# Attention and experts on one core: the sums of second weights move behind the splits of first weights, and the last product is added and stored in two halves

## The edit

GpSimd makes the sums of second weights at the end of its turn, behind the two splits of first weights for period g + 2. ScalarE rounds them and VectorE takes their low parts in the middle of the period that follows, in every period alike; SyncE stores them behind the stores of the split weights. The wait of the load on `s_summed` is as before. Apart from that, the last product of all signals its first bank by itself, and it is added and stored bank by bank.

```diff
--- before.py
+++ after.py
@@ -332,6 +332,8 @@
         m_kept = sem("m_kept")
         folded = sem("folded")
         late_stored = sem("late_stored")
+        last_half = sem("last_half")
+        last_kept = sem("last_kept")
 
         X_PIECES = PAIRS * B
         LAST = PAIRS * STEPS
@@ -693,8 +695,6 @@
                         load_weights(g + 2)
                     else:
                         sp.dma_start(stage[:, 0, 4 * BLOCK:RAW], expert_w[0, :, 4 * BLOCK:RAW]).then_inc(w_in[0], 16)
-                if g > 0:
-                    store_sums(g)
                 sp.wait_ge(w_split, NW * (g + 1))
                 if g == 0:
                     store_first(0)
@@ -702,6 +702,8 @@
                 if g + 1 < PERIODS:
                     sp.wait_ge(w_split, NW * (g + 1) + 2)
                     store_first(g + 1)
+                if g > 0:
+                    store_sums(g)
                 if g == 11:
                     sp.wait_ge(weights_kept, 2)
                     turned = logits_t[:].rearrange("p b t -> p (b t)")
@@ -744,8 +746,14 @@
                 store_late(n, P2)
                 sp.wait_ge(folded, 7 * (pair - 1) + 6)
                 store_late(n, P5)
-                sp.wait_ge(m_kept, NP * n + 7)
-                store_late(n, P4)
+                if n == SLOTS - 1:
+                    rows = late_out[n // E, DM // 2:DM, 0:T].rearrange("(c p) t -> c p t", p=P)
+                    for half in range(2):
+                        sp.wait_ge(last_kept, half + 1)
+                        sp.dma_start(rows[half], kept_product(P4)[:, half]).then_inc(late_stored, 16)
+                else:
+                    sp.wait_ge(m_kept, NP * n + 7)
+                    store_late(n, P4)
 
             for n in range(SLOTS + 1):
                 for b in range(BEATS):
@@ -760,7 +768,7 @@
                         store_pair(E - 1)
             store_pair(SLOTS - 1)
             sp.wait_ge(out_stored, 32)
-            sp.wait_ge(late_stored, 16 * 4 * LATE_PAIRS)
+            sp.wait_ge(late_stored, 16 * (4 * LATE_PAIRS + 1))
 
 
         @block.tensor
@@ -1159,6 +1167,8 @@
                     pe.matmul(dst, hi, high, start=fp == 0, stop=False)
                     pe.matmul(dst, hi, low, start=False, stop=False)
                     mm = pe.matmul(dst, lo, high, start=False, stop=fp == FPAIRS - 1)
+                    if q == NP * SLOTS - 1 and fp == FPAIRS - 1 and c == 0:
+                        mm.then_inc(last_half, 1)
                 if fp == FPAIRS - 1:
                     mm.then_inc(l2_done, 1)
 
@@ -1418,8 +1428,6 @@
                     keep_logits()
                 if g > 0:
                     keep_first(g)
-                if g == 1:
-                    round_sums(1)
                 if g == TOTALS[-1][0] + 1:
                     for j in range(TJ // 2):
                         scale_first(j)
@@ -1444,6 +1452,8 @@
                 if g < 2:
                     round_weights(g + 1, 1)
                 round_hidden(g, 1)
+                if g > 0:
+                    round_sums(g)
                 if g < 2:
                     round_weights(g + 1, 2)
                 round_hidden(g, 2)
@@ -1455,8 +1465,6 @@
                         round_late(1, c)
                 if 0 < g < PERIODS - 2:
                     round_weights(g + 2, 0)
-                if 0 < g and not change:
-                    round_sums(g + 1)
                 if 0 < g < PERIODS - 2:
                     round_weights(g + 2, 1)
             round_sums(PERIODS)
@@ -1801,8 +1809,6 @@
                 change = g + 1 == PERIODS
                 if g > 0:
                     first_combine(g)
-                if g == 1:
-                    split_second(1)
                 if (g - 1, 4) in TOTALS:
                     split_hidden(g - 1, 3)
                 if g > 0:
@@ -1826,6 +1832,8 @@
                     sinkhorn_rows(0)
                 read_side(g, 0)
                 add_tile(g - 1, 0)
+                if g > 0:
+                    split_second(g)
                 split_hidden(g, 2)
                 read_side(g, 2)
                 add_tile(g - 1, 1)
@@ -1835,8 +1843,6 @@
                 for j in range(3, TJ):
                     read_side(g, j)
                     add_tile(g - 1, j)
-                    if j == 3 and 0 < g and not change:
-                        split_second(g + 1)
             for j in range(TJ):
                 if j > 0 and j + 1 < NP:
                     split_late(1, j + 1)
@@ -1938,6 +1944,17 @@
             def keep_product(n, m):
 
                 q, c = NP * n + m, TOTAL_OF[m]
+                if q == NP * SLOTS - 1:
+                    dve.wait_ge(m_kept, q - NP + 1)
+                    dve.wait_ge(folded, 7 * LATE_PAIRS)
+                    for half in range(2):
+                        if half == 0:
+                            dve.wait_ge(last_half, 1)
+                        else:
+                            dve.wait_ge(l2_done, q + 1)
+                        dve.tensor_tensor(kept_product(c)[:, half], kept_product(c)[:, half], l2_banks(q)[:, half],
+                                          ALU.add).then_inc(last_kept, 1)
+                    return
                 dve.wait_ge(l2_done, q + 1)
                 if n % E == 0:
                     if n > 0 and m == 1:
@@ -2166,10 +2183,10 @@
                     sum_weights(g + 2)
                 if g + 1 < PERIODS:
                     split_weights(g + 1, 2)
-                sum_second(g + 1)
                 if 0 < g < PERIODS - 2:
                     for i in range(2):
                         split_weights(g + 2, i)
+                sum_second(g + 1)
                 if 4 <= g < 4 + SUMS:
                     sum_late(1, g - 4)
             pool.wait_ge(done[P1], 2 * FPAIRS)
```

## The program it belongs to

```python
def reference(q, k, v, w1, b1, w2, moe_w_gate, moe_w1, moe_w2):
    # attention: B, H, S, D = 4, 8, 576, 64, with a bias made by a small network of the positions
    attn_out = attention(q, k, v, w1, b1, w2)
    x = attn_out.transpose(0, 2, 1, 3).reshape(B * S, H * D)      # 2304 x 512
    logits = x @ moe_w_gate                                       # 2304 x 8
    P = exp(logits - logits.max())
    for _ in range(8):                                            # balancing of rows and columns
        P /= P.sum(1, keepdims=True) + 1e-09
        P /= P.sum(0, keepdims=True) + 1e-09
        P *= N / E
    out = 0
    for e in range(8):                                            # F = 1024 hidden columns
        out += P[:, e:e + 1] * (maximum(x @ moe_w1[e], 0) @ moe_w2[e])
```

## Where the time went without the edit

| | |
|---|---|
| median of 3 runs | 1787.34 us |
| profiled execution, its own time | 1789.04 us |
| its span | 1787.2 us |
| TensorE (PE) busy | 1758.1 us, 98% |
| VectorE (DVE) busy | 1262.1 us, 71% |
| ScalarE (ACT) busy | 759.6 us, 43% |
| GpSimd (POOL) busy | 564.2 us, 32% |
| granted TensorE clock, mean | 0.997 |
| PE idle before its first-layer matmuls of the first pass (L976) | 15.2 us |

### Profiler output for the unedited kernel

The page is one execution under the profiler, slowest core; times in us unless marked ns, Lnnn a source line. Parts: engine busy times, 40 slices in busy tenths (PEclk is TensorE's granted clock), DMA queues, the critical chain, the costliest instruction groups (busy, mean ns, idle before and its releaser), DMA issues.

```text
span 1787.2 us, 29436 instructions
## 1 busy us (share of the span) xinstructions
PE 1758.1 (98%) x10544; PEld 1623.4 (91%) x10544; DVE 1262.1 (71%) x1974; ACT 759.6 (43%) x1274; POOL 564.2 (32%) x411
## 2 busy tenths in 40 slices
PE   8999999889999999999999999999999999999999
PEld 4677888688899999998999999999999999999998
DVE  9877777578766666665666666666777666676668
ACT  8878788433444444443223223223332232232322
POOL 0232346679899999993020000000000000000000
PEclk9999999999999999999999999999999999999999
DMA  7776663577788888886987877777778777777764
GB/s 238 211 183 165 162 168 78 218 272 280 284 304 308 304 302 304 303 315 229 333 273 255 271 253 255 267 256 261 258 256 305 256 249 271 255 265 256 255 217 177
DMA packets 192430, 450.05 MB, mean 252 GB/s; under 512 B 25888, under 2 KB 98096, under 8 KB 167728
## 3 DMA queue, kind: packets, MB, share of 16 engines
q1 hardware_dynamic: 192160, 448.29, 74.7%
q10 hardware_dynamic: 144, 0.09, 0.0%
HBM read 315.46 MB, written 132.85 MB: 251 GB/s over the span
## 4 chain that ended last, share of the span: by engine, by line
PE 89%; DVE 3%; POOL 3%; issue 1%; DMA 1%; ACT 0%; POOLq 0%; DVEq 0%
PE banks L1137 9%; PE banks L1139 9%; PE banks L1138 9%; PE banks L1159 9%; PE banks L1161 9%; PE banks L1160 9%; PE banks L892 5%; PE banks L1012 4%; PE banks L1011 4%; PE banks L1010 4%; PE banks L976 4%; PE banks L980 4%; PE banks L978 4%; PE banks L858 4%; PE banks L837 2%; PE banks L838 2%
## 5 line engine op out<-in xcount | busy, mean ns | idle before, releaser
L1137 PE MATMUL banks<-x_hi,w 128*128 128x384 f32 x896 | 299.6, 334 | 2.1 <-DMA w<-w_parts 2.1
L1159 PE MATMUL banks<-high,w 128*128 128x384 f32 x896 | 299.4, 334 | 0.4 <-DVE t_sum_r L1935 0.4
L1139 PE MATMUL banks<-x_hi,w 128*128 128x384 f32 x896 | 299.3, 334 | 0.0
L1161 PE MATMUL banks<-high,w 128*128 128x384 f32 x896 | 299.3, 334 | 0.0
L2083 POOL TENSOR_TENSOR w<-stage,w 128x1024 fp32r<-128x1024 f32 (+1 forms) x96 | 246.2, 2570 | 43.9 <-ACT w L1318 43.3
L1138 PE MATMUL banks<-x_r,w 128*128 128x384 f32 x704 | 235.2, 334 | 0.0
L1137 PEld LDWEIGHTS banks<-x_hi,w 128*128 128x128 f32 x896 | 168.2, 188 | 3.2 <-DMA w<-w_parts 3.1
L1159 PEld LDWEIGHTS banks<-high,w 128*128 128x128 f32 x896 | 168.1, 188 | 0.7 <-issue 0.7
L1161 PEld LDWEIGHTS banks<-high,w 128*128 128x128 f32 x896 | 168.2, 188 | 0.0
L1139 PEld LDWEIGHTS banks<-x_hi,w 128*128 128x128 f32 x896 | 168.1, 188 | 0.0
L976 PE MATMUL banks<-x_hi,w 128*128 128x384 f32 x448 | 153.0, 341 | 15.2 <-DVE col_sum L1729 5.7
(11 more groups left out here) (193 smaller groups left out, 3727.4 us busy)
## 6 DMA issues: line engine op xcount, KB each, us to landing
w<-w_parts SPq DMA_DIRECT2D x448, 256.0 KB, 4.1
w<-w_parts SPq DMA_DIRECT2D x112, 1024.0 KB, 5.9
w_parts<-w SPq DMA_DIRECT2D x32, 1792.0 KB, 7.5
stage<-in_expert_w SPq DMA_DIRECT2D x32, 1024.0 KB, 4.8
w_parts<-w SPq DMA_DIRECT2D x96, 256.0 KB, 4.4
raw<-in_qk SPq DMA_DIRECT2D x32, 576.0 KB, 6.6
w_parts<-w_sums_hi SPq DMA_DIRECT2D x32, 512.0 KB, 3.1
w_parts<-w_sums_r SPq DMA_DIRECT2D x32, 512.0 KB, 4.1
```

The costliest lines, as they stand in the source:

```text
L1137: pe.matmul(dst, hi[:, f], high[:, i, :], start=fresh and i == 0, stop=False, skip_group_check=True)
L1139: mm = pe.matmul(dst, lo[:, f], high[:, i, :], start=False, stop=i == 1, skip_group_check=True)
L1159: pe.matmul(dst, hi, high, start=fp == 0, stop=False)
L1161: mm = pe.matmul(dst, lo, high, start=False, stop=fp == FPAIRS - 1)
```

## Timing with the edit

The kernel now needs 5.2% more time.

The changed kernel took 1881.05 us (median of 6 runs, 1877.64 to 1882.81) against 1787.8 us (6 runs) for the kernel before: ratio 1.0519, 95% interval 1.0506 to 1.0533. It is 93 us slower, and all but about 8 us of this is lost in the first pass over the experts.

What follows compares the result with a forecast made beforehand. The prediction took a closed loop of GpSimd's sums and the uncovered load to bound the first pass: 103 us plus about 7 us, less 12 us absorbed, about 98 us slower. It forecast 1885 us, between 1866 and 1906.

Steps and rivals of the forecast that it cites:

- A closed loop about the load: First pass over the experts: the load waits for GpSimd's sums with no GpSimd work covering it; no later TensorE work shortens this.
- Its length: One GpSimd turn in the first pass: 14.5 us of work plus about 5.3 us of load with its issue, 19.8 us.
- The sum: First pass: 103 us from the turns and about 7 us for the first load, 12 us absorbed, leaving about 98 us.
- 27 times 3.8, or 103 us: GpSimd's 27 turns in the first pass: each 3.8 us longer, from a mean of 16.0 us to 19.8 us.
- The first uncovered load, about 7 us: Start of GpSimd's turns in the first pass: the first load that comes uncovered adds about 7 us.
- The lead that absorbs 12 us: End of the first pass: TensorE had GpSimd's results early, and 12 us of that lead absorb as much of the loss.
- The cause as the prediction named it: First pass: the load left uncovered by GpSimd's new order, with two splits before the sums, makes the kernel about 98 us slower.
- The rounding and the low part move to where both engines wait anyway: Middle of the next period: ScalarE's rounding and VectorE's low parts fall where both engines wait anyway; no time given for it.
- The end in halves: Very end of the kernel: only about half of the last 0.95 us add follows the last matmul, worth some 0.4 us.
- The other side: First pass: lead and short waits absorb all of the load, TensorE stays the bound, 1786.9 us; within 0.2% had chance 0.03.

## Review

### Why the prediction was right

**The main cause.** The change closed two loops of waits in the first pass, and either alone is enough to set the time. One goes through the load: GpSimd's sums of second weights now come last in a turn, the load of the next raw weights waits for them, and the next turn begins with what it loads. GpSimd waits 6.1 us for it in each turn on average, and a turn takes 19.5 us where it took 16.0. The other goes through the store of the sums: it now stands behind all other stores, so the one buffer of the sums comes free late; and those stores, issued right behind the load, lengthen it by 1.4 us. Where the change's orders were undone one by one the kernel took:

| GpSimd's order | order of the stores | time |
|---|---|---|
| changed | changed | 1881.05 us |
| back | changed | 1867.23 us |
| changed | back | 1845.39 us |
| back | back | 1783.25 us |

The last row still has the later rounding and the end in halves, and the kernel before took 1788.3 us. One order undone alone gives 14 or 36 us, both give 98: each loop hides most of the other. With the 1 MB load issued in two halves, so that the first weights don't wait for the sums, the changed kernel took 1805.4 us, and with the order of the stores back as well 1782.1 us. That shows that the wait on the sums, and not their late place as such, is what costs.

**A closed loop about the load** (right). The prediction said that the load would stand uncovered behind the sums and that no later TensorE work could shorten the loop. GpSimd waited 165.2 us for loads in 27 turns.

**Its length** (19.8 us forecast, 19.5 measured): two terms were off and cancelled, which was luck. From 365.40 to 891.27 us there are 27 turns of 19.48 us. The load with its issue was put at 5.3 us from the 4.8 of before; as a wait it took 6.1 (165.2 us in 27 turns), since stores followed it at once. With the stores in the old order it landed in 4.9 us again and the kernel took 35.7 us less. GpSimd's own work was put at 14.5 us, from one turn of before, and took 13.3 (19.48 less 6.12 and the 0.1 of its other wait). From 425 to 800 us its split of 128x1024 took 2.38 us on average where it took 2.85, while VectorE was busy 154 us of 375 instead of 256. The share alone does not settle it: with VectorE busy 214 us of 375 the split took 2.81 us in one kernel (GpSimd's order alone put back) and 2.43 in another (the load in two and the order of the stores back). The Trainium skill, "SBUF — State Buffer", section "SBUF: two separate sides", says that a VectorE operation with two SBUF inputs and a GpSimd operation that reads SBUF exclude each other for a whole instruction. The trace of the kernel before agrees with it: a VectorE subtraction that takes 0.54 us elsewhere took 2.39 us, from 612.55 to 614.94, beside GpSimd's split that ended at 614.53. How much of the shorter splits comes of this no run isolates.

**The sum** (98 us forecast, 93.7 in the spans). 27 times 3.8, or 103 us: measured 92.8 (525.9 us of turns against 433.1). The first uncovered load, about 7 us: measured 4.05 (365.40 less 361.35). The lead that absorbs 12 us: measured 11.3 (the last turn starts 96.8 us later, ScalarE's copy in the last period 85.5). Not in the sum: 8.2 us between that copy and the end. Of them 4.9 are one wait of TensorE at the next pass's first product, whose weights SyncE loads only behind the last sums' store: its first run of such loads starts 14.5 us after that copy (925.0 less 910.5) where it was 1.9 us (826.9 less 825.0), and the wait ends 4.8 us after that start. The view names no releaser for this wait, so the link is read from the order and the times. The rest of the 8.2 us was not traced.

**The cause as the prediction named it** (incomplete, and the number was in part luck). It laid the whole loss on GpSimd's order and took the stores to be harmless. With the uncovered load alone, that is with the sums stored straight behind the load as before, a turn took 18.2 us and the kernel 1845.4 us, some 20 us below the range that the prediction gave; the moved store brought the other 35.7 us. With GpSimd's order put back alone the kernel still took 1867.2 us, in a loop of 18.9 us through the store of the sums: SyncE issued it behind the store of first weights, which waits for GpSimd's two splits, it landed 9.2 us later, and only then was the sums' one buffer free. In the changed kernel this loop is about as long as the other: in six turns GpSimd waited for the store too, 2.9 us in all. The Trainium skill, "DMA: Bandwidth & Descriptors", section "Queues, rings and completion order", says that an engine of the DMA takes the descriptors of one queue in their order; all these transfers are SyncE's, and the sums' second store lands after 11.5 us behind the others in the changed kernel and after 5.0 us ahead of them with the order of the stores back, which agrees.

**The rounding and the low part move to where both engines wait anyway** (right that it costs nothing, missed that it gains). With both orders back and this part left, the kernel took 1783.25 us, 5 us less than before, ratio 0.9969 (0.9958 to 0.9979): TensorE's waits in the first pass fell from 15.2 to 6.1 us, against a new wait of 4.0 us at the next pass. In the old order the first of these roundings and low parts held ScalarE and VectorE in waits for the sums, ahead of copies that TensorE needed.

**The end in halves** (0.4 us forecast, none found). Alone it gave a ratio of 1.0008 (0.9998 to 1.0017). The prediction's step that only half the add follows the last matmul failed because VectorE was in another operation until 0.1 us after the last matmul's start. The add ended 0.12 us sooner, and the two stores took 0.6 us longer to issue than the one; from the last matmul's start to the end it was 4.35 us, before 4.32.

**The other side** (the lead and short waits absorb the load, and TensorE stays the bound): refuted. The lead absorbs 11 us once; the load is waited for in every turn.

### What to carry to other kernels

When an operation that frees a buffer is moved to the end of an engine's turn, look at what the next turn begins with: if it is the data of the load that the operation releases, the load's whole landing is waited for in each turn, and a lead is used up once. Do the same for every transfer that the change moves in an issuing engine's order: what stands ahead of it waits for something, and what stands close behind a load can make it land later (here by 1.4 us). Where undoing one part brings little back, undo them in pairs, since two loops of nearly equal length hide each other. A forecast that comes out does not show its cause: here the named wait alone gave 1845.4 us, and only its own run showed that.

A wait on a buffer that holds two kinds of data can be cut in two: with the load issued as two transfers and the stores in their old order, the late sums cost nothing, at 1782.1 us.

### What the runs showed of the hardware

- A load of 1 MB landed in 4.9 us when the first store was issued 2.3 us behind it, and in 6.3 us when it came 0.4 us behind, on the same queue. With both orders back it landed in 6.0 us although the first store came 6 to 7 us behind it; there a store of 1.8 MB, which took 7.3 us to land, had been issued about 4.5 us ahead of it.
- A store of 512 KB landed in 5.0 us when only the load and one other store of 512 KB were issued shortly ahead of it, and in 11.5 us when another 2.6 MB of stores stood between, with the same share of the DMA busy in both kernels (0.70 of its time from 425 to 800 us).
- GpSimd's split of 128x1024 took 2.85 us on average with VectorE busy 68% of the time (256.40 of 375 us) and 2.38 us with VectorE busy 41%, but 2.81 and 2.43 us in two kernels with VectorE busy 57%.
- A VectorE subtraction of 128x384 took 0.54 us by itself and 2.39 us beside a GpSimd split, ending 0.4 us after it.
